# One-hot columns of every expert list from one VectorE comparison instead of sixteen ScalarE steps

## What was changed

ScalarE's steps for the one-hot columns are gone, with their buffer and their constant, and VectorE's comparison, so far for list 0 alone, is made for every list. ScalarE now handles the expert products in order with nothing between them. TensorE's order of work is the same; it waits for one comparison per list.

```diff
-                if k == 0:
-                    dve.wait_ge(s_list, at("ninp"))
-                    V.scalar_tensor_tensor(place_oh[:], place[:].unsqueeze(1).to_broadcast([P, NT, HALF]), -1.0,
-                                           ninp[:].unsqueeze(2).to_broadcast([P, NT, HALF]), ALU.mult, ALU.is_equal
-                                           ).then_inc(s_ohv, 1)
+                dve.wait_ge(s_list, at("ninp"))
+                V.scalar_tensor_tensor(place_oh[:], place[:].unsqueeze(1).to_broadcast([P, NT, HALF]), -1.0,
+                                       ninp[:].unsqueeze(2).to_broadcast([P, NT, HALF]), ALU.mult, ALU.is_equal
+                                       ).then_inc(s_oh2, 1)
...
-            act.wait_ge(s_const, LATE_CONST)
-
-            def places(k):
-
-                base = (k - 1) * (NT + 4)
-                act.wait_ge(s_list, k * KL + LIST_AT["ninp"])
-                for t in range(NT):
-                    act.activation(place_off[:, t], place[:], ACT.Abs, bias=ninp[:, t:t + 1], scale=1.0).then_inc(s_oh2, 1)
-                    yield
-                for m in range(4):
-                    act.wait_ge(s_oh2, base + 3 * m + 3)
-                    act.activation(place_oh[:, 3 * m:3 * m + 3], place_off[:, 3 * m:3 * m + 3], ACT.Relu, bias=one_f[:], scale=-1.0
-                                   ).then_inc(s_oh2, 1)
-                    yield
-
...
             def token_ids(k):
                 pe.wait_ge(s_list, k * KL + LIST_AT["ida"])
-                pe.wait_ge(*((s_oh2, k * (NT + 4)) if k else (s_ohv, 1)))
+                pe.wait_ge(s_oh2, k + 1)
```

More of the change, by code:

```diff
@@ L81, in build @@
         waiting = sb("waiting", [P, E], F32)
-        one_f = sb("one_f", [P, 1], F32)
         spare = sb("spare", [P, 1], F32)
@@ L107, in build @@
             place_oh = sb("place_oh", [P, NT, HALF], BF16, second)
-            place_off = sb("place_off", [P, NT, HALF], F32, second)
         xT = [xT_yT[:, n] for n in range(2)]
@@ L326, in build @@
         s_yr, s_ye = sem("y_rows_in_psum"), sem("y_rows_copied")
-        s_ohv, s_later = sem("first_places_ready"), sem("later_round_steps")
+        s_later = sem("later_round_steps")
         s_out = [sem("out_written0"), sem("out_written1")]
@@ L445, in build @@
         CONSTS = H + 18
-        LATE_CONST = H + 21
+        LATE_CONST = H + 20
         w1_v = w1.rearrange("e (c p) f -> e p c f", p=P)
@@ L576, in _ @@
             const(pool.iota(waiting[:], [[1, E]], base=1, channel_multiplier=0, allow_small_or_imprecise_dtypes=True))
-            const(pool.memset(one_f[:], 1.0))
             assert n_const[0] == LATE_CONST
@@ L915, in _ @@
             tiles = expert_tiles()
[L917 to L941, removed]
             for _ in tiles:
```

## What the kernel has to compute

```python
def _moe2_ref(x, w_gate, w1, w2):        # the last of three stages
    N, D = x.shape                       # 1536, 512
    E = w_gate.shape[1]                  # 8 experts, F = 1024
    cap = N // E                         # 192 tokens each
    logits = x @ w_gate
    order = np.argsort(-logits.flatten())
    for idx in order:                    # greedy: best logit first
        tok, e = idx // E, idx % E
        if assigned[tok] >= 0 or counts[e] >= cap:
            continue
        assigned[tok] = e
        counts[e] += 1
    for e in range(E):
        mask = assigned == e
        out[mask] = np.maximum(x[mask] @ w1[e], 0.0) @ w2[e]
```

## Where the time went without the edit

| | |
|---|---|
| median of 3 runs | 1397.26 us (1393.48 to 1397.77) |
| profiled execution, its own time | 1388.1 us |
| its span | 1386.3 us |
| busy share PE, DVE, ACT, POOL | 97%, 61%, 39%, 7% |
| PE busy, 1194.5 to 1214.7 us (one assignment phase of 20.2 us) | 19.48 us |
| DVE busy in it | 17.05 us |
| ACT busy in it | 8.80 us |

### Profiler output for the unedited kernel

One profiled execution on the slowest core, in us unless ns is written; L12 is line 12 of the kernel. 1 busy time (PEld: TensorE's weight loads), 2 busy tenths in 40 slices (PEclk: granted clock), 3 DMA queues, 4 the chain that ended last, 5 costly groups with the idle time before them and its releaser, 6 DMA issues.

```text
span 1386.3 us, 21111 instructions
## 1 busy us (share of the span) xinstructions
PE 1339.5 (97%) x7802; PEld 1209.7 (87%) x7802; DVE 850.6 (61%) x1893; ACT 537.9 (39%) x930; POOL 95.3 (7%) x112
## 2 busy tenths in 40 slices
PE   8999999999999999999999999999999967999997
PEld 5888799988889999988899999888899846889997
DVE  5559776666665566686665666666656457886000
ACT  5777433343333333453333333333343111344421
POOL 5650100000000000000000000000000000101201
PEclk9999999999999999999999999999999976999999
DMA  8752011122111111221111112211112015674620
GB/s 187 183 150 63 31 61 61 63 98 80 61 61 61 61 61 61 89 94 61 62 61 61 61 61 73 100 69 61 61 61 76 31 46 184 227 255 168 204 96 24
DMA packets 92569, 125.57 MB, mean 91 GB/s; under 512 B 37216, under 2 KB 43360, under 8 KB 92512
## 3 DMA queue, kind: packets, MB, share of 16 engines
q1 hardware_dynamic: 90464, 118.53, 26.1%
q0 software_dynamic: 2048, 6.29, 1.5%
HBM read 118.52 MB, written 6.29 MB: 90 GB/s over the span
## 4 chain that ended last, share of the span: by engine, by line
PE 88%; DVE 7%; ACT 2%; issue 1%; POOL 1%; DMA 1%; SPq 0%; DVEq 0%; POOLq 0%
PE PS L1636 23%; PE PS L1635 23%; PE PS L1634 23%; PE PS L1934 5%; PE PS L1917 5%; PE PS L1766 2%; DVE G L1529 2%; PE PS L1737 1%; PE PS L1747 1%; PE PS L1964 1%; DVE w1lo L1039 1%; ACT place_oh L869 0%; DVE xlo L1045 0%; PE PS L1900 0%; ACT sc L715 0%
## 5 line engine op out<-in xcount | busy, mean ns | idle before, releaser
L1634 PE MATMUL PS<-xhi,w1hi 128*128 128x384 f32 x896 | 300.3, 335 | 0.8 <-DVE w1lo L1039 0.5
L1636 PE MATMUL PS<-xhi,w1lo 128*128 128x384 f32 x896 | 299.7, 335 | 0.0
L1635 PE MATMUL PS<-xlo,w1hi 128*128 128x384 f32 x896 | 299.5, 334 | 0.0
L1634 PE MATMUL PS<-w2hi,hhi 128*128 128x512 f32 x744 | 289.6, 389 | 2.5 <-ACT acc L778 1.2
L1636 PE MATMUL PS<-w2hi,hlo 128*128 128x512 f32 x744 | 290.0, 390 | 0.0
L1635 PE MATMUL PS<-w2lo,hhi 128*128 128x512 f32 x744 | 290.0, 390 | 0.0
L1203 DVE SCALAR_TENSOR_TENSOR acc<-PS,prob_e,acc 128x512 f32<-128x512 f32 x180 | 134.7, 748 | 158.3 <-PE PS L1636 158.3
L742 ACT CAST w2hi<-raw 128x2048 fp32r<-128x2048 f32 x31 | 59.3, 1912 | 353.6 <-PE PS L1636 353.6
L1634 PEld LDWEIGHTS PS<-xhi,w1hi 128*128 128x128 f32 x896 | 168.2, 188 | 3.7 <-issue 1.5
L1635 PEld LDWEIGHTS PS<-xlo,w1hi 128*128 128x128 f32 x896 | 168.2, 188 | 1.2
L1636 PEld LDWEIGHTS PS<-xhi,w1lo 128*128 128x128 f32 x896 | 168.1, 188 | 0.0
(11 more groups left out here) (239 smaller groups left out, 1602.6 us busy)
## 6 DMA issues: line engine op xcount, KB each, us to landing
raw<-in_w SPq DMA_DIRECT2D x64, 1024.0 KB, 5.6
expert_weights<-in_w SPq DMA_DIRECT2D x10, 2048.0 KB, 11.1
raw<-in_w SPq DMA_DIRECT2D x3, 2048.0 KB, 8.1
first_expert_w<-in_w SPq DMA_DIRECT2D x3, 2048.0 KB, 14.5
vs<-in_v SPq DMA_DIRECT2D x16, 192.0 KB, 3.2
x_rows<-acc SPq DMA_DIRECT2D x2, 1536.0 KB, 7.9
vw<-in_v SPq DMA_DIRECT2D x16, 120.0 KB, 3.0
qs<-in_qT SPq DMA_DIRECT2D x4, 384.0 KB, 3.7
```

What stands on the lines that cost most here:

```text
L1634: T.matmul(o, whi, xh, start=first, stop=False, skip_group_check=shared)
L1635: T.matmul(o, whi, xl, start=False, stop=False, skip_group_check=shared)
L1636: return T.matmul(o, wlo, xh, start=False, stop=last, skip_group_check=shared)
```

## On the chip

Slower: a run takes 0.55% more time than it did.

The changed kernel took 1403.26 us (median of 13 runs, 1396.99 to 1430.66) against 1394.80 us (13 runs of the kernel before, 1393.48 to 1413.59). The ratio is 1.0055, with a 95% interval of 1.0043 to 1.0068: 0.55% longer, 7.7 us. The ratio compares fast runs only and leaves out two slow ones of the changed kernel, 1424.72 and 1430.66 us, so it needn't give the 8.5 us that lie between the medians. On a second chip the same kernel took 1401.53 us against 1398.17 us, a ratio of 1.0032 (1.0019 to 1.0045), 4.5 us by the ratio and 3.4 us by the medians. The forecast was 1400.8 us, +3.5 us.

The account below looks back on a forecast made before the run. TensorE and VectorE taking turns in phases 2 to 6 set the time, ScalarE not: +6.5 us comparison, -2.5 us waits, -0.5 us activations, +3.5 us on 1397.3 us, 1400.8 us; 1396 to 1405 us 8 times in 10.

Parts of the forecast that it names:

- The comparison adds 1.3 us to each of five phases, +6.5 us.: VectorE's 1152-column comparison, round 1 of phases 2 to 6, delays TensorE's second part of G: five times 1.3 us, no slack.
- The removal of ScalarE's steps gives 2.5 us of waits and 0.5 us of late copies back, -3.0 us.: TensorE's 2.9 us wait for the last one-hot columns over five lists counted as 2.5 us gained, delayed activations 0.5 us.
- late copies: ScalarE activations delayed behind the one-hot steps; removing those steps may give 0.5 us more.
- The sum, +3.5 us.: Whole kernel: +6.5 - 2.5 - 0.5 = +3.5 us on 1397.3 us, giving 1400.8 us, 0.25% longer.
- The strongest way to the other side: Later rounds absorb most of VectorE's delay (4.2 us waits in round 3), the 2.9 us gained fully: about 1395 us.
- That the clock's falls are an accident of one execution: Experiments' rival, phases 2 to 6: waits alone cost it all, clock 1.0 throughout in another profile; no chance given.
- That the change brings the stalls: Experiments' rival: stalls cost 2.6 us of a phase each, and the kernel before has none, near 1388 us; no chance given.

## Afterwards

### Why the prediction's time came out right, in part by luck, with a cost put too small

The measured cost was 7.7 us on one chip (ratio 1.0055, interval 1.0043 to 1.0068) and 4.5 us on another (1.0032, 1.0019 to 1.0045). The forecast was +3.5 us, 1400.8 us with a range of 1396 to 1405 us, and the median came at 1403.26 us. The direction and the range held, but the time came this close in part by luck. The prediction counted from 1397.3 us, the median of three runs, and 13 runs of the kernel before have a median of 1394.80 us. From there its +3.5 us lead to 1398.3 us, 5 us under the measured time, and the cost on that chip was twice the forecast. The prediction gave 0.36 to what happened there, a kernel more than 0.3% slower. The main cause is the one forecast, VectorE's comparison in the middle of a round of the threshold search, for which TensorE waits 1.43 us instead of 0.18 us. But its cost has two parts, and the prediction had only the first.

**The comparison adds 1.3 us to each of five phases, +6.5 us.** This was right. TensorE's wait for the second part of the mask went from 0.18 us to 1.43 us, and with the comparison added alone and the clock held up, a phase took 21.8 us instead of 20.5 us. The later rounds took up nothing of it.

**The removal of ScalarE's steps gives 2.5 us of waits and 0.5 us of late copies back, -3.0 us.** The mechanism was right, the size a little small. TensorE's waits for the one-hot columns, 2.9 us in five phases, are gone. A phase of the changed kernel at full clock takes 21.17 us, 0.6 us less than with the comparison added alone. In phase 6, where the longest of these waits stood (1.16 us), the removal gave 1.35 us (25.15 us against 23.80 us, both at full clock and with the same stall). That is 3.9 us in five phases; how much of it is late copies no run shows. ScalarE was busy for 33 us less over the whole kernel, and no more than these 3.9 us came back as time.

**The sum, +3.5 us.** Nearly right as the direct cost. It was 0.6 to 0.7 us in each of phases 2 to 5 and less than 0.1 us in phase 6, which took 21.20 us before the change already: 2.8 us in all. TensorE's waits, counted separately, grew by 3.7 us (4.3 us to 8.0 us).

**The step that was missing: what a longer wait does to TensorE's clock.** The prediction took every product to cost after the change what it cost before. But after the 1.4 us waits the granted clock often fell from 1.00 to 0.50 (2.4 to 1.2 GHz), within 2.0 us and for 3.4 to 6.8 us, and TensorE was busy all that time. Such a phase took 22.4 to 24.1 us instead of 21.17 us, 1.2 to 2.9 us more. One profile of the changed kernel had this in two phases of five, another in four. In four profiles with such waits, of the changed kernel and of the kernel before with the comparison added, it followed 13 of 20 of them. After the 0.2 us waits of the kernel before it didn't happen; there the clock fell only behind stalls of about 2.5 us. With products that nobody needs put into the waits, so that 0.3 us of idle time was left, it followed none of 15. The changed kernel then had a ratio of 1.0017 (1.0008 to 1.0026), 2.4 us. The same products put into the kernel with the comparison added alone made it shorter, 1405.03 us against 1408.45 us on one chip. This shows that the longer waits bring the falls.

How much of the cost they are differs by chip. About 2.8 us are the waits. On the second chip, where the changed kernel cost 3.4 to 4.5 us, that leaves some 1 us for the clock, and two profiles compared phase by phase give 0.6 us. It is so little because the kernel before loses time to its own falls: about 3.5 us behind two stalls, against 4.1 us in the changed kernel. On the chip with 7.7 us nearly 5 us are left. The one profile of the changed kernel there shows four falls, which cost about 10 us in its five phases. But it was one of the two slowest executions, and the only profile of the kernel before there has no fall in the phases and is 5 us shorter than any of its other runs. So that the 5 us are the clock is inferred and not shown. The runs speak for it: the eleven under 1410 us range from 1396.99 us at a mean clock of 0.984 to 1408.62 us at 0.975, about 1.3 us for each thousandth.

The Trainium skill tells of this in "TensorE: Matmul & The Clock Gate". The section on a second failure mode says that a kernel that stands idle often and briefly between groups of products loses and regains the clock again and again, and this trace agrees, with the clock at 0.50 for 6.8 us behind a wait of 1.43 us. The page's first rule, in the section on oscillation, is for waits longer than these, and by it alone the clock would have stayed at 1.00; the measurement decides.

**"The strongest way to the other side", later rounds absorbing the delay and 1395 us.** It didn't happen. The 4.2 us that VectorE waits for TensorE in round 3 were no slack. With the comparison added and the ScalarE steps kept they stayed 4.2 us, and with the ScalarE steps gone 0.4 us was left (both with the longer wait filled with products, so that the clock held there). They came from TensorE's own wait for the one-hot columns, which stands just before that round.

**That the clock's falls are an accident of one execution** doesn't fit the 13 of 20 against none of 15. **That the change brings the stalls**, in which VectorE waits up to 3.4 us at the end of a phase's search, is answered by a second profile of the kernel before, which has them as well. Cutting the comparison into four pieces kept the clock up behind them in the profile, but made each phase 21.34 us or more, and the ratio was 1.0030 (1.0020 to 1.0041), no different from the uncut one.

### What to carry to other kernels

Moving work from an engine with time to spare to the one that takes turns with TensorE can cost its full duration on the path, as it did here (1.3 us of 1.35), however much it shortens the sum over the engines; ask which wait ends last, and between which two steps the new one stands. Price a longer wait of TensorE twice: once for its length, and once for the products behind it if the granted clock falls, which here cost up to 2.9 us for a wait of 1.4 us. A wait that you see on one engine may be the shadow of another's, and is then no slack: look for what the engine it waits for was itself waiting for. And take two profiles of the kernel before, and more than three runs: the profile used here was 5 us shorter than any other run, and the median of three was 2.5 us above that of 13. Phases compared one by one, at the same clock and without a stall, gave the 0.7 us of a phase, where the spans would have given 13 us for the kernel.

### What the runs showed of the hardware that was not expected

- A wait of TensorE of 1.34 to 1.45 us in an otherwise busy stretch is enough for the granted clock to fall to 0.50, but it doesn't fall each time: it followed 13 of 20 such waits in four profiles, and none of the 15 places where the wait was filled with products down to some 0.3 us.
- Half speed behind these waits cost 2.9 us in a phase for 6.8 us of it and 1.2 us for 3.4 us, which is less than half of its length. The 3.4 us behind a stall cost 1.6 us, about half (25.40 us instead of 23.76 us for phase 4 with the products). That VectorE's steps set part of the pace in the first case is a guess.
- At the end of the search of two or three phases VectorE and ScalarE both stood still until nearly the same moment (in the kernel before 1211.22 and 1211.32 us), VectorE for up to 3.4 us, and TensorE lost about 2.6 us by it (23.76 us instead of 21.18 us for a phase at full clock). Nine of ten profiles have these stalls, of kernels changed and unchanged; the first profile of the kernel before has none. Who gives the late signal the trace doesn't say, and it stays open.
